# A fused attention, routing and expert kernel: last routing round without ranking, a shorter chain of routing steps, and tokens turned ahead

## What was changed

- The last round (7) ranks nothing: all tokens still free go to the expert that isn't full (`assign_rest`). Its key row, comparisons, counts and search for the filler are gone, and its slots, picks and gather come in the third dense block at blocks 2 to 7.
- The chain of a round is shorter. The counts start from a row that holds 1 - CAP plus the loads, and a ninth column of `want` (the free tokens) makes the count of tokens ahead directly; `fillers` has 4 operations in place of 8, `assign` one before `assigned` in place of two, `slots` 3 in place of 5. Token numbers are one float16 column (one copy in place of two steps).
- The counts of round 1 all stand between the first expert's products (six of them stood before these products); `across`, `spread`, loads and picks of later rounds move, some of them to the middle of a product.
- Tokens are turned ahead: those of a group's first expert after the last up block of the dense block before, those of its second expert between the first's down products. `x_gt` has a buffer for each expert, and the copies by ScalarE move ahead with them.
- w1 is loaded in two halves, each with a semaphore of its own; the first product waits for the first half.

Places moved for rounds 2 to 6 and the changed buffers are left out of the diff below where they repeat the same pattern.

```diff
@@ -403,9 +405,11 @@
                 sp.wait_ge(expert_known, r + 1)
                 n = sp.value_load(expert_of[e][0:1, 0:1], min_val=0, max_val=E - 1)
                 if r >= 2:
-                    sp.wait_ge(m_done, NM * (r - 2) + NH)
-                sp.dma_start(w1[e][:, :, :], w1_d[bass.ds(n, 1), :, :].rearrange("o (c p) f -> p (o c) f", p=P))\
-                  .then_inc(w1_loaded[e], 16)
+                    sp.wait_ge(m_done, NM * (r - 2) + EC)
+                for half in range(2):
+                    cols = slice(half * FE // 2, (half + 1) * FE // 2)
+                    sp.dma_start(w1[e][:, :, cols], w1_d[bass.ds(n, 1), :, cols].rearrange("o (c p) f -> p (o c) f", p=P))\
+                      .then_inc(w1_loaded[e][half], 16)
                 if r >= 2:
                     sp.wait_ge(m_done, NM * (r - 1))
...
@@ -527,7 +530,7 @@
 
                 pool.wait_ge(tok_ready, r + 1)
                 if r >= 2:
-                    pool.wait_ge(m_done, NM * (r - 2) + TURNS)
+                    pool.wait_ge(x_turned, TURNS * (r - 1))
...
-                    if j < NG - 1 and f == (8 if j == 0 else 1):
-                        gather(2 * j + 2)
-                if 0 < j < NG - 1:
-                    gather(2 * j + 3)
+                    if j == 0 and f == 7:
+                        gather(2)
+                    if j == 1 and f == 1:
+                        gather(4)
+                    if j == 2 and f == 1:
+                        gather(6)
+                    if j == 2 and f == 7:
+                        gather(7)
+                if j == 1:
+                    gather(5)
...
             def copy_x(r):
 
-                for k, (t, rows) in enumerate(ROWS[r % 2]):
-                    act.wait_ge(m_done, NM * r + k + 1)
-                    width = rows.stop - rows.start
-                    nc.scalar.copy(x_gt[:, :, t * P + rows.start:t * P + rows.stop],
-                                   m_bank(r, k)[:, 0:DC * width].rearrange("p (c n) -> p c n", n=width)).then_inc(h_copied, 1)
+                j, e = r // 2, r % 2
+                if e == 0 and j:
+                    act.wait_ge(g_ready, FC * j)
+                    act.wait_ge(down_done, FC * j - 1)
+                for k, (t, rows) in enumerate(ROWS[e]):
+                    act.wait_ge(x_turned, TURNS * r + k + 1)
+                    at, width = t * P + rows.start - e * CAP, rows.stop - rows.start
+                    nc.scalar.copy(x_gt[e][:, :, at:at + width],
+                                   x_bank(r, k)[:, 0:DC * width].rearrange("p (c n) -> p c n", n=width)).then_inc(x_copied, 1)
...
                 j, e = r // 2, r % 2
-                copy_x(r)
+                if r < 2:
+                    copy_x(r)
...
-                    if r == 5 and f == 6:
-                        store_keys(7)
                 if e == 1:
                     for f in range(2):
                         wi_top(j, f)
+                    if r in (2, 4, 6) and m == 1:
+                        copy_x(r + 1)
...
+                if j < NG - 1:
+                    copy_x(2 * j + 2)
...
-                nc.vector.tensor_tensor(out=want[:, :, :], in0=eq[:, :, :], in1=per_tile(free), op=ALU.mult)\
+                nc.vector.tensor_copy(want[:, :, E], free[:, :])
+                nc.vector.tensor_tensor(out=want[:, :, 0:E], in0=eq[:, :, :], in1=per_tile(free), op=ALU.mult)\
...
@@ -881,32 +896,38 @@
 
                 dve.wait_ge(counted, NT * (r + 1))
                 dve.wait_ge(want_ready, r + 1)
-                chain.after(nc.vector.tensor_reduce(out=off[:, :], in_=COUNT, axis=AX, op=ALU.add))
-                chain.after(nc.vector.tensor_scalar(out=place[:, :], in0=off[:, :], scalar1=-1.0, scalar2=2.0 * N,
-                                                    op0=ALU.mult, op1=ALU.add))
-                chain.after(nc.vector.tensor_tensor(out=lack[:, :, :], in0=COUNT, in1=per_expert(room), op=ALU.subtract))
-                chain.after(nc.vector.tensor_tensor(out=lack[:, :, :], in0=lack[:, :, :], in1=want[:, :, :], op=ALU.mult))
+
+
+                chain.after(nc.vector.tensor_tensor(out=lack[:, :, :], in0=COUNT, in1=want[:, :, 0:E], op=ALU.mult))
                 chain.after(nc.vector.tensor_reduce(out=off[:, :], in_=lack[:, :, :], axis=AX, op=ALU.add))
-                chain.after(nc.vector.scalar_tensor_tensor(out=fills[:, :], in0=off[:, :], scalar=0.0, in1=free[:, :],
+                chain.after(nc.vector.scalar_tensor_tensor(out=fills[:, :], in0=off[:, :], scalar=1.0, in1=BEHIND,
                                                            op0=ALU.is_equal, op1=ALU.mult))
-                chain.after(nc.vector.tensor_tensor(out=fills[:, :], in0=fills[:, :], in1=place[:, :], op=ALU.mult))
-                nc.vector.tensor_reduce(out=part_max[:, :], in_=fills[:, :], axis=AX, op=ALU.max).then_inc(part_ready, 1)
+                nc.vector.tensor_reduce(out=part_max[:, :], in_=fills[:, :], axis=AX, op=ALU.min).then_inc(part_ready, 1)
 
             def first_filler(r):
                 dve.wait_ge(across_done, r + 1)
-                nc.vector.tensor_reduce(out=top[:, :], in_=ACROSS, axis=AX, op=ALU.max).then_inc(top_ready, 1)
+                nc.vector.tensor_reduce(out=top[:, :], in_=ACROSS, axis=AX, op=ALU.min).then_inc(top_ready, 1)
 
             def assign(r):
 
                 dve.wait_ge(top_spread, r + 1)
-                chain.after(nc.vector.scalar_tensor_tensor(out=taken[:, :], in0=place[:, :], scalar=TOP, in1=free[:, :],
...
+                chain.after(nc.vector.scalar_tensor_tensor(
+                    out=got[:, :, :], in0=BEHIND.unsqueeze(2).to_broadcast([P, NT, E + 1]), scalar=TOP, in1=want[:, :, :],
+                    op0=ALU.is_le, op1=ALU.mult))
+                nc.vector.tensor_tensor(out=assigned[:, :, :], in0=assigned[:, :, :], in1=got[:, :, 0:E], op=ALU.add)\
                   .then_inc(round_done, 1)
+                chain.after(nc.vector.tensor_tensor(out=free[:, :], in0=free[:, :], in1=got[:, :, E], op=ALU.subtract))
                 chain.after(nc.vector.tensor_scalar(out=cap_val[:, :], in0=free[:, :], scalar1=2 * BIG, scalar2=-BIG,
                                                     op0=ALU.mult, op1=ALU.add))
+
+            def assign_rest():
+
+
+                chain.after(nc.vector.tensor_scalar(out=not_full[:, :], in0=full[:, :], scalar1=-1.0, scalar2=1.0,
+                                                    op0=ALU.mult, op1=ALU.add))
+                chain.after(nc.vector.tensor_tensor(out=got[:, :, 0:E], in0=per_tile(free), in1=per_expert(not_full), op=ALU.mult))
+                nc.vector.tensor_tensor(out=assigned[:, :, :], in0=assigned[:, :, :], in1=got[:, :, 0:E], op=ALU.add)\
+                  .then_inc(round_done, 1)
 
             def close_expert(r):
 
@@ -924,27 +945,23 @@
                 nc.vector.tensor_tensor(out=full[:, :], in0=full[:, :], in1=full_new[:, e, :], op=ALU.add)
                 chain.after(nc.vector.tensor_scalar(out=full_pen[:, :], in0=LOADS, scalar1=float(CAP), scalar2=-BIG,
                                                     op0=ALU.is_ge, op1=ALU.mult))
-                nc.vector.tensor_scalar(out=room[:, :], in0=LOADS, scalar1=-1.0, scalar2=float(CAP),
-                                        op0=ALU.mult, op1=ALU.add).then_inc(room_ready, 1)
-
-            FAR = 16384.0
+                nc.vector.tensor_scalar(out=start_row[:, :, 0:E], in0=LOADS[0:1, :].unsqueeze(1).to_broadcast([1, NT, E]),
+                                        scalar1=1.0 - CAP, scalar2=None, op0=ALU.add).then_inc(room_ready, 1)
...
-                chain.after(nc.vector.tensor_tensor(out=lack[:, :, :], in0=lack[:, :, :], in1=assigned[:, :, :], op=ALU.mult))
-                chain.after(nc.vector.tensor_reduce(out=off[:, :], in_=lack[:, :, :], axis=AX, op=ALU.add))
-                chain.after(nc.vector.scalar_tensor_tensor(out=slot[:, :], in0=free[:, :], scalar=FAR, in1=off[:, :],
-                                                           op0=ALU.mult, op1=ALU.add))
+                chain.after(nc.vector.tensor_tensor(out=lack[:, :, :], in0=assigned[:, :, :],
+                                                    in1=full_new[:, e, :].unsqueeze(1).to_broadcast([P, NT, E]), op=ALU.mult))
+                chain.after(nc.vector.scalar_tensor_tensor(out=lack[:, :, :], in0=SLOTS, scalar=1.0, in1=lack[:, :, :],
+                                                           op0=ALU.add, op1=ALU.mult))
+                chain.after(nc.vector.tensor_reduce(out=slot[:, :], in_=lack[:, :, :], axis=AX, op=ALU.add))
 
             def picks(r, tiles):
 
-                e = r % 2
                 for c in tiles:
-                    last = nc.vector.tensor_scalar(out=in_slot[:, c, :], in0=slot_iota[:, e * CAP:(e + 1) * CAP],
+                    last = nc.vector.tensor_scalar(out=in_slot[:, c, :], in0=slot_iota[:, :],
                                                    scalar1=slot[:, c:c + 1], scalar2=None, op0=ALU.is_equal)
```

(152 more changed lines are left out.)

368 lines of the change are left out of this document (165 added, 203 removed).

## The computation

```python
# attention: B, H, S, D = 2, 8, 768, 64; 4 sink keys and a window of 128
a = softmax(where(keep, q @ k.T / sqrt(D), -1e9));  x = a @ v        # x is [1536, 512]
# experts: N, D, E, F = 1536, 512, 8, 1024; cap = N // E = 192
logits = x @ w_gate
order = np.argsort(-logits.flatten())
assigned = -np.ones(N); counts = np.zeros(E)
for idx in order:                       # greedy, best pair of token and expert first
    tok, e = idx // E, idx % E
    if assigned[tok] >= 0 or counts[e] >= cap:
        continue
    assigned[tok] = e
    counts[e] += 1
for e in range(E):
    mask = assigned == e
    out[mask] = np.maximum(x[mask] @ w1[e], 0.0) @ w2[e]
# dense block: 512 -> 2048 -> 512
h = out @ w_in
g = np.maximum(h, 0.0) + alpha * np.minimum(h, 0.0)
return g @ w_out
```

## Where the time went without the edit

| what | value |
|---|---|
| time, median of 3 runs | 728.21 us (727.48 to 730.35) |
| profiled execution | 724.58 us, span 722.8 us |
| TensorE matmul busy | 655.3 us, 91% |
| VectorE busy | 441.8 us, 61% |
| ScalarE busy | 302.4 us, 42% |
| GpSimd busy | 277.8 us, 38% |
| chain that ended last | PE 69%, DVE 16%, DMA 6%, ACT 4%, issue 3%, POOL 2% |

### One profiled run, no edit

One profiled execution on the slowest core, in us unless ns is written; L12 is line 12 of the kernel. 1 busy time (PEld: TensorE's weight loads), 2 busy tenths in 40 slices (PEclk: granted clock), 3 DMA queues, 4 the chain that ended last, 5 costly groups with the idle time before them and its releaser, 6 DMA issues.

```text
span 722.8 us, 13497 instructions
## 1 busy us (share of the span) xinstructions
PE 655.3 (91%) x5211; PEld 576.0 (80%) x5222; DVE 441.8 (61%) x1196; ACT 302.4 (42%) x705; POOL 277.8 (38%) x275
## 2 busy tenths in 40 slices
PE   7899998888889898997987999999889999999995
PEld 3788887457789787877976889898878888998994
DVE  6678877985446689853757969555398660013321
ACT  5677773011022454531114556412345552227663
POOL 8877750010101455530014555500355443017663
PEclk9899999999999899998998999999989999999998
DMA  7377745251520070045052006302500142000001
GB/s 229 132 252 258 266 145 182 83 186 71 198 102 2 0 277 24 1 132 211 1 216 83 1 1 237 106 2 69 209 24 1 48 187 66 0 1 1 1 0 44
DMA packets 27232, 73.21 MB, mean 101 GB/s; under 512 B 2840, under 2 KB 2912, under 8 KB 27168
## 3 DMA queue, kind: packets, MB, share of 16 engines
q1 hardware_dynamic: 23008, 60.69, 23.9%
q0 software_dynamic: 2048, 6.29, 2.8%
q10 hardware_dynamic: 2112, 5.35, 2.0%
HBM read 66.00 MB, written 6.33 MB: 100 GB/s over the span
## 4 chain that ended last, share of the span: by engine, by line
PE 69%; DVE 16%; DMA 6%; ACT 4%; issue 3%; POOL 2%; ACTq 0%; POOLq 0%; DVEq 0%
PE bank L1510 15%; PE bank L1499 14%; PE bank L1377 11%; PE bank L1382 11%; DVE beats L852 6%; PE bank L1224 3%; PE bank L1301 3%; DMA rank_row<-key_row 3%; PE bank L1170 2%; DMA key_row<-key_t 2%; PE bank L1245 2%; PE bank L1188 2%; DVE ties L861 2%; DMA k_raw<-k_t 1%; ACT x_gt L677 1%
## 5 line engine op out<-in xcount | busy, mean ns | idle before, releaser
L541 POOL TENSOR_TENSOR wi_lo<-w_in,wi_hi 128x512 fp32r<-128x512 f32 x64 | 86.8, 1359 | 280.3 <-ACT wi_hi L670 280.2
L852 DVE TENSOR_SCALAR beats<-rank_row,key 128x512 bf16<-128x512 f32 (+11 forms) x196 | 130.9, 694 | 7.6 <-PE bank L1303 7.6
L556 POOL TENSOR_TENSOR g_lo<-g,g_hi 128x384 fp32r<-128x384 f32 x64 | 79.1, 1236 | 37.9 <-ACT g_hi L721 37.9
L1510 PE MATMUL bank<-wo_hi,g_hi 128*128 128x512 f32 x192 | 76.5, 398 | 0.0
L1510 PE MATMUL bank<-wo_hi,g_lo 128*128 128x512 f32 x192 | 75.8, 395 | 0.0
L1510 PE MATMUL bank<-wo_lo,g_hi 128*128 128x512 f32 x192 | 75.6, 394 | 0.0
L1138 DVE SCALAR_TENSOR_TENSOR g<-bank,g_neg 128x384 f32<-128x384 f32 x64 | 35.4, 553 | 59.7 <-ACT g_neg L716 59.3
L714 ACT ACTIVATE g_neg<-bank 128x384 f32<-128x384 f32 x64 | 31.4, 491 | 86.9 <-PE bank L1499 85.6
L1129 DVE TENSOR_TENSOR wo_lo<-w_out,wo_hi 128x512 fp32r<-128x512 f32 x64 | 48.4, 756 | 29.6 <-ACT wo_hi L723 29.4
L1301 PEld LDWEIGHTS bank<-want,beats 128*128 128x128 bf16 x1152 | 37.9, 96 | 32.6 <-issue 14.8
L1008 DVE TENSOR_TENSOR y_lo<-bank,y_hi 128x192 fp32r<-128x192 f32 x32 | 11.2, 356 | 83.9 <-ACT y_hi L698 83.9
(11 more groups left out here) (167 smaller groups left out, 1439.9 us busy)
## 6 DMA issues: line engine op xcount, KB each, us to landing
w_a<-moe_w SPq DMA_DIRECT2D x8, 2048.0 KB, 8.7
w_b<-moe_w SPq DMA_DIRECT2D x8, 2048.0 KB, 10.1
k_raw<-k_t SPq DMA_DIRECT2D x11, 512.0 KB, 4.6
q_raw<-q_t SPq DMA_DIRECT2D x11, 512.0 KB, 3.7
rank_row<-key_row ACTq DMA_DIRECT2D x6, 768.0 KB, 5.4
w_in<-moe_w_in SPq DMA_DIRECT2D x8, 512.0 KB, 4.8
w_out<-moe_w_out SPq DMA_DIRECT2D x8, 512.0 KB, 4.8
v_sb<-v_rows SPq DMA_DIRECT2D x12, 256.0 KB, 3.2
```

The costliest lines, as they stand in the source:

```text
L541: nc.gpsimd.tensor_tensor(out=wi_lo[:, f % 2, :, :], in0=w_in[:, :, f * P:(f + 1) * P], in1=wi_hi[:, f % 2, :, :].bitcast(F32), op=ALU.sub ...
L556: nc.gpsimd.tensor_tensor(out=g_lo[:, f % 3, :], in0=g[:, f % 2, :], in1=g_hi[:, f % 3, :].bitcast(F32), op=ALU.subtract)\
L852: return nc.vector.tensor_scalar(out=beats[:, c % 3, lo:hi], in0=rank_row[:, lo:hi], scalar1=key[:, c:c + 1], scalar2=None, op0=op)
L1510: last = nc.tensor.matmul(DOWN_BANK[t][:, :], a[:, f % 3, t * P:(t + 1) * P], w[:, f % 2, :], start=(f == 0 and n == 0), stop=(f == FC - 1 ...
```

## Expected

The prediction took TensorE to bound nearly everything behind the attention, by its own work and its waits for routing steps. Terms of -11, -7, -6 and -7 sum to -31, from 728 to 697 us, range 687 to 710.

## Timing with the edit

The kernel now needs 5.1% less time.

The changed kernel takes 691.38 us (median of 4 runs, 691.09 to 691.72) against 728.65 us for the kernel before (median of 4 runs, 727.48 to 730.35): 37.3 us less, a ratio of 0.9487 with a 95% interval of 0.9467 to 0.9507. Its profiled execution has a span of 689.6 us where the kernel before had 722.8. The profile of the kernel before is of an execution of 724.6 us, faster than any of its four timed runs, so what is read from the two profiles adds up to 33.2 us and not to 37.3.

A forecast was written before the change was run, and what follows sets the result against it.

The forecast's parts named there:

- The last round, predicted -11: Third dense block: round 7's ranking and the wait for its key row go, some 3 us stay; -11 us.
- The first expert, predicted -7 and kept: First expert's products start near 158.5 us in place of 165.5, -7 us, and the second expert should keep this.
- Tokens turned ahead, predicted -6: Heads of experts: most of 6.1 us waiting for x_gt and the dearer half of the turns' latency go; -6 us.
- Shorter chain and later places, predicted -7: Waits for part_max (6.5 us behind 195 us) and like waits in first dense block and second group shrink; -7 us.
- the way to the other side: New places and turns cost each group some 10 us in new waits, giving 735 us; chance of slower 0.02.

## Afterwards

### Why the prediction was right in sum, and wrong in two of its terms

The prediction said 697 us, 687 to 710, as the sum of four terms; measured were 691.38 us. The main cause of the gain is that TensorE, which bounds everything behind the attention, waits less for the routing steps that stand in its order: from 195 us on its waits for them and for the copied tokens fell from 31.1 to 11.3 us, and its own busy time fell by 10.4 us over the kernel. The clearest single price is that of the last round: the kernel before with this round's ranking taken out and nothing else changed ran in 716.5 us against 729.3, 12.8 us less. The second is the placement of steps in the second group: the changed kernel with them put back ran in 700.4 us against 690.0, 10.4 us more.

- **The last round, predicted -11.** It was worked out as the difference between a dense block with a round beside it (82.1 us) and one without (68.0), less some 3 us for what stays. Measured: -12.8 us with this part alone, and the block, counted to the next expert's first product, went from 83.8 to 72.2 us. The size is right. Of the 11.6 us in the block the 12 counts are 0.33 us each, 4.0 in all, and TensorE's waits for the round's comparisons and search were 5.5; the granted clock rose from 0.96 to 1.00. The prediction also named a wait for the round's key row; the trace shows none, since VectorE went on to the first comparison without a gap, and took 3.0 us for its first two pieces with GpSimd busy beside it, where two of the same size take 1.2 elsewhere.
- **The first expert, predicted -7 and kept.** This step failed. The products did start sooner, by 6.4 us counted from the start of routing, and the second expert by 8.1. But the prediction said that the second expert would keep the gain, and in the changed kernel it took 36.7 us in place of 27.4, so that the dense block behind it began 1.2 us later than before. The loss is made by the change itself, by the order of round 2's comparisons and counts that is told below: with the old places of rounds 2 and 3 the same block began 98.1 us behind the start of routing, where it was 107.7 in the kernel before and 108.9 in the changed one. The forecast also took the head start at its full length. Six counts had been moved from ahead of the first expert's products to between them; with them put back the first product came 4.9 us later, but the second expert's only 1.8 us later, because between the products the six counts take 3.1 us of their own. And the tokens were there 1.1 us sooner, not 2.
- **Tokens turned ahead, predicted -6.** Right in kind and too large. With the tokens turned at the head of each expert again the kernel took 693.9 us, 3.9 us more than the changed kernel on the same chip (2.5 more than its first measurement). Six waits for the copy came back, 4.2 us in all. The transposes themselves only move, and the prediction counted part of them as saved.
- **Shorter chain and later places, predicted -7.** This was one lump for several things with different signs. In the second group the places gave -10.4 us. In the first group the new places cost: with rounds 2 and 3 at their old places the changed kernel took 684.0 us, 6 to 7 us *less*. The prediction said only that such losses could happen in each group, as the way to the other side, and didn't look for where. The chain: with seven steps put back into every round the time rose to 695.7 us, of which about 3 us lie behind the start of routing.

That the sum came within 6 us of the time is in part luck: the -7 of the first expert was gone at the first dense block, and the first dense block and the second group, for which the fourth term had -7 and the third a part of its -6, became 8.6 and 11.7 us shorter. The two misses have opposite signs.

So 37.3 us is the sum of larger gains and one loss. The loss is an order on two engines that disagrees. VectorE had comparison 7 of round 2 behind the rest of the second expert's first output tile; TensorE had count 7 right behind the product that this tile comes from. VectorE stood idle for 4.1 us before the tile, then TensorE for 2.1 us before the count, and so three times, 6.4 us of TensorE's time in all. The second expert took 36.7 us in place of 26.2 with the old places, and the granted clock (full speed is 2.4 GHz) was 0.91 in it and 1.00 with the old places. Of the 10.4 us between them 4.2 are TensorE busy for longer with the same matmuls: behind the second and the third wait the clock fell to 1.2 GHz, where eight matmuls took 2.78 us and not 1.55. A wait of 2.1 us therefore cost about 3.5.

What stays open. The parts measured one at a time give -12.8, -10.4, -3.9, about -3, -0.9 for the counts (not clear of the scatter), and +7 for the first group's places, together about -24 of -37 us. That they don't add up may be because they were taken out of different surroundings; no run shows it. The largest piece without a price of its own is the first dense block. It took 88.1 us before, and 80.4 us in the run that has the old places there but the shorter chain and the turning ahead. The kernel before waited 4.7 us in this block for the search's input, 3.9 us of it at once:

```profile
PE bank L1309 <- DVE part_max L893: 4.7, 2, 3.9
```

The run with the old places waited 0.6 us. That the shorter chain is what did this is argued from these waits and not shown, since the chain was lengthened only in a kernel with the new places; there the block took 81.3 us in place of 79.5.

### What to carry to other kernels

Where two engines run fixed programs that feed each other, write both orders side by side: whatever the consumer takes next must not stand, on the producer, behind something that waits for the consumer. A row of "idle, then the other idle" on the two timelines is the sign. Two different orders without it, one with all comparisons ahead of the tiles and one with the counts a product later, both took the second expert from 36.7 to about 27 us, and the kernel was 5 to 7 us of 691 faster. A head start that is won by moving work from ahead of a stage into it is worth the head start less that work (4.9 us became 1.8 here). Price a block with and without a piece of side work from two like blocks of the same trace, both cut at the same steps.

### What the hardware showed that was not expected

A VectorE comparison of 128x256 elements takes 0.34 us, but one in the changed kernel's second dense block took 4.43 us. The timelines of VectorE and of GpSimd around it:

```profile
380.03 4.43 DVE L867 TENSOR_SCALAR beats<-rank_row,key 128x256 bf16<-128x256 f32 x1
```

```profile
379.83 1.30 POOL L544 TENSOR_TENSOR wi_lo<-w_in,wi_hi 128x512 fp32r<-128x512 f32 x1
381.07 1.01 POOL L559 TENSOR_TENSOR g_lo<-g,g_hi 128x384 fp32r<-128x384 f32 x1
382.03 1.29 POOL L544 TENSOR_TENSOR wi_lo<-w_in,wi_hi 128x512 fp32r<-128x512 f32 x1
383.28 1.02 POOL L559 TENSOR_TENSOR g_lo<-g,g_hi 128x384 fp32r<-128x384 f32 x1
385.54 1.43 POOL L544 TENSOR_TENSOR wi_lo<-w_in,wi_hi 128x512 fp32r<-128x512 f32 x1 [1.25 <-ACT wi_hi L679]
```

GpSimd ran four operations without a gap from 379.8 to 384.3 us, and the comparison, begun at 380.0, ended at 384.5, as soon as GpSimd paused. The profiles of three other executions show the same comparison at 4.43, 4.43 and 4.68 us, and each of the eight comparisons of the changed kernel that took over twice the shortest time of their shape ran beside work of GpSimd. No run was made to separate this from other causes. The Trainium skill, "SBUF — State Buffer", section "SBUF: two separate sides", says that VectorE and GpSimd share a pair of ports by an exclusive lock, when the VectorE instruction runs in a 2-port mode or has two inputs in SBUF, and that the loser is blocked for the whole of the other's instruction. The trace agrees with the blocking, and adds that one VectorE instruction sat behind four of GpSimd in a row; that the comparison runs in such a mode isn't shown by it. In this kernel TensorE waited 1.7 us for a comparison soon after, at 387.9 us, so a burst of work on GpSimd can reach TensorE by way of the routing steps on VectorE.
